# Another order of the seven products, split softmax steps, and folded scores cut straight from PSUM

## The edit

Four things are altered together.

- The two halves of the tokens swap roles in the seven products, so that their order is P1, P5, P3, P6, P7, P2, P4 at slots 6, 7, 8, 10, 11, 12, 13 from the chunk's first slot (before: P1, P2, P5, P6, P3, P7, P4 at 7, 10, 11, 12, 13, 14, 15). The mixing of factors, the cuts (`CUT_Y`), the folds, the `w_out` blocks and the stores follow this order.
- The softmax's maximum (`soft1`, VectorE) and exponential (`exp1`, ScalarE) become steps of their own. In rounds after the first they stand at slots 0, 1, 2, 3, and both score steps at slots 22 and 23 of the round before.
- The transposed second-softmax weights ("folded scores") are no longer copied to SBUF first: ScalarE writes `a_hi` from the PSUM bank, and VectorE subtracts `a_hi` from the same bank to write `a_lo`. Before, ScalarE copied the bank, then ScalarE made `a_hi` and GpSimd `a_lo` from the copy (VectorE the first `a_lo`). The bank is free when `a_lo` is written, no longer after the copy.
- The slots of the second softmax and of the weight work (`mix_wy`, `cut_wy`, `prep`, `store_w2`) move by some places.

```diff
-PRODUCTS_Y = ("P1", "P2", "P5", "P6", "P3", "P7", "P4")
-AT_Y = {"P1": 7, "P2": 10, "P5": 11, "P6": 12, "P3": 13, "P7": 14, "P4": 15}
+PRODUCTS_Y = ("P1", "P5", "P3", "P6", "P7", "P2", "P4")
+AT_Y = {"P1": 6, "P5": 7, "P3": 8, "P6": 10, "P7": 11, "P2": 12, "P4": 13}
+CUT_Y = {0: ((1, 3),), 1: ((1, 4),), 2: ((1, 5),), 3: ((1, 6),), 4: ((0, 0),), 6: ((0, 1),), 7: ((0, 2),)}
...
-            "turn2": (("at_kept", k2 + 1),),
+            "turn2": (("a_lo", k2 + 1),),
...
         if r == 0:
-            at[0].append(("scores1", 1, 0))
+            at[0] += ("scores1", 1, 0), ("scores1", 1, 1)
+            at[1] += ("soft1", 1, 0), ("soft1", 1, 1)
+            at[2] += ("exp1", 1, 0), ("exp1", 1, 1)
+        elif x < B:
+            at[0].append(("soft1", x, 0))
+            at[1].append(("exp1", x, 0))
+            at[2].append(("soft1", x, 1))
+            at[3].append(("exp1", x, 1))
         if r + 2 < B:
-            at[SLOTS - 1].append(("scores1", r + 2, 0))
+            at[22].append(("scores1", r + 2, 0))
+            at[23].append(("scores1", r + 2, 1))
...
-        if e == 3 and g < NY:
-            self.put("mix_y", g, 0)
-        if e == 7:
-            self.put("mix_y", g, 1)
-            self.put("mix_y", g, 2)
-            self.put("mix_y", g, 3)
-        for c in ((1, 2), (3, 4), (), (5,), (6,), (), (), ())[e] if g else ():
-            self.put("cut_y", g - 1, c)
-        if e == 4 and g < NY:
-            self.put("cut_y", g, 0)
+        if g < NY:
+            for k in {3: (0,), 5: (1,), 6: (2,), 7: (3,)}.get(e, ()):
+                self.put("mix_y", g, k)
+        for behind, c in CUT_Y.get(e, ()):
+            if 0 <= g - behind < NY:
+                self.put("cut_y", g - behind, c)
...
-    y_of = y[0], y12, y[1], y[4]
+    y_of = y12, y[0], y[2], y[5]
...
-                e.activation(a_raw[x % 2][:, :, at:min(at + n * P, S)], turned, ACT.Copy
-                             ).then_inc(sems["at_kept"], 1)
+                e.activation(a_hi[x % 2][:, :, at:min(at + n * P, S)], turned, ACT.Copy
+                             ).then_inc(sems["a_hi"], 1)
...
-            elif name == "cut_a":
-                x, n = args
-                q.wait_ge("gate_val", 2 * SLOTS * (x - 1))
-                q.wait_ge("at_kept", GROUPS * x + 2 + n)
-                tokens = slice(n * HALF, (n + 1) * HALF)
-                e.activation(a_hi[x % 2][:, :, tokens], a_raw[x % 2][:, :, tokens], ACT.Copy
-                             ).then_inc(sems["a_hi"], 1)
...
+            elif name == "cut_a":
+                x, g = args
+                k, n = GROUPS * x + g, len(tiles_of(g))
+                q.wait_ge("a_hi", k + 1)
+                at = 2 * g * P
+                tokens = slice(at, min(at + n * P, S))
+                bank_a = bank[turned_in[k] % NBANK][:, 0:KA * n * P].rearrange("p (k c) -> p k c", k=KA)
+                if g == GROUPS - 1:
+                    bank_a = bank_a[:, :, at - OVER:P]
+                e.tensor_tensor(a_lo[x % 2][:, :, tokens], bank_a, a_hi[x % 2][:, :, tokens].bitcast(F32), ALU.subtract
                                 ).then_inc(sems["a_lo"], 1)
```

More of the change, by code:

```diff
@@ L39 @@
 NY = B * CHUNKS
-PRODUCTS_Y = ("P1", "P2", "P5", "P6", "P3", "P7", "P4")
-AT_Y = {"P1": 7, "P2": 10, "P5": 11, "P6": 12, "P3": 13, "P7": 14, "P4": 15}
+PRODUCTS_Y = ("P1", "P5", "P3", "P6", "P7", "P2", "P4")
+AT_Y = {"P1": 6, "P5": 7, "P3": 8, "P6": 10, "P7": 11, "P2": 12, "P4": 13}
+CUT_Y = {0: ((1, 3),), 1: ((1, 4),), 2: ((1, 5),), 3: ((1, 6),), 4: ((0, 0),), 6: ((0, 1),), 7: ((0, 2),)}
 NY_W = 7 * CHUNKS
 RING_Y = 8
[L44 to L47, removed]
+MIXED_WY = ((1, 0, 0), (2, 0, 1), (3, 0, 2), (4, 0, 3), (8, 1, 0), (9, 1, 1), (10, 1, 2), (11, 1, 3),
+            (18, 2, 0), (20, 2, 1), (20, 2, 2), (22, 2, 3))
+MADE_WY = ((0, 0), (1, 5), (2, 6), (3, 1), (4, 2), (5, 3), (7, 4), (9, 7), (10, 8), (11, 9), (12, 12), (13, 13), (13, 10),
+           (15, 11), (17, 14), (20, 15), (21, 16), (23, 17), (23, 18), (24, 19), (25, 20))
 NF = DF2 // P
@@ L123, in head @@
         stage("scores1", 0, 0), stage("scores1", 0, 1)
-        stage("soft1", 0, 0), stage("soft1", 0, 1)
+        stage("soft1", 0, 0), stage("exp1", 0, 0), stage("soft1", 0, 1), stage("exp1", 0, 1)
         put("load_pk", 1)
@@ L135, in head @@
         self.build()
-        stage("back", 0, 2), stage("turn2", 0, 0), stage("exp2", 0, 2), stage("norm2", 0, 2), stage("turn2", 0, 1)
-        put("cut_a", 0, 0)
+        stage("back", 0, 2), stage("turn2", 0, 0), stage("exp2", 0, 2), put("cut_a", 0, 0)
+        stage("norm2", 0, 2), stage("turn2", 0, 1)
+        put("cut_a", 0, 1)
     def plan(self, r):
@@ L149, in plan @@
         if x < B:
-            for slot, name, g in ((0, "scores1", 1), (0, "soft1", 0), (0, "soft1", 1),
[5 rows of a table removed]
+            for slot, name, g in ((3, "turn1", 0), (3, "recip1", 0), (4, "turn1", 1), (4, "recip1", 1), (5, "pack", 0),
[4 rows of a table added]
                 at[slot].append((name, x, g))
@@ L160, in plan @@
                 at[9].append(("load_q", x + 1))
-            at[16].append(("cut_a", x, 0))
-            at[18].append(("cut_a", x, 1))
+            for g, slot in enumerate((15, 19, 21)):
+                at[slot].insert(0, ("cut_a", x, g))
         else:
@@ L174, in plan @@
         at[1].append(("load_w2", r))
-        for k, slot in enumerate((5, 5, 6, 6, 13, 14, 21) if r else (13, 14, 15, 21, 22, 22, 23)):
+        for k, slot in enumerate((5, 5, 6, 7, 13, 13, 15) if r else (15, 15, 16, 18, 20, 22, 23)):
             at[slot].append(("prep", r, k))
@@ L179, in plan @@
         if r:
-            at[22].append(("store_w2", r))
+            at[16].append(("store_w2", r))
         if r == 0:
-            at[0][:0] = ("turn2", 0, 2), ("cut_a", 0, 1)
-            at[6].append(("load_wy_raw", 1))
-            at[16].append(("load_wy_raw", 2))
+            at[0][:0] = ("turn2", 0, 2), ("cut_a", 0, 2)
+            at[4].append(("load_wy_raw", 1))
+            at[13].append(("load_wy_raw", 2))
         if r < 2:
@@ L200, in multiply_y @@
         if g % CHUNKS == CHUNKS - 1 and PRODUCTS_Y[c] in ("P7", "P4"):
-            self.late.append(("send_x3", g // CHUNKS, int(PRODUCTS_Y[c] == "P7")))
+            self.late.append(("send_x3", g // CHUNKS, int(PRODUCTS_Y[c] == "P4")))
     def after_hidden(self, s):
@@ L226, in round @@
         at = self.plan(r)
-        banked = ("scores1", "soft1", "turn1", "recip1", "pack", "pack_T", "scores2", "back", "exp2", "norm2", "turn2")
+        banked = ("scores1", "soft1", "exp1", "turn1", "recip1", "pack", "pack_T", "scores2", "back", "exp2", "norm2", "turn2")
         for slot in range(SLOTS):
@@ L290, in ramp @@
                 self.after_hidden(NY * CHUNK + 1)
-                self.multiply_y(NY - 1, 1)
-                self.after_hidden(NY * CHUNK + 3)
+                self.multiply_y(NY - 1, 2)
+                self.after_hidden(NY * CHUNK + 2)
             self.product(q, "P6")
@@ L304, in ramp @@
             else:
-                self.after_hidden(NY * CHUNK + 4)
-                self.multiply_y(NY - 1, 2)
+                self.after_hidden(NY * CHUNK + 3)
                 self.multiply_y(NY - 1, 3)
@@ L344 @@
 SEMS = ("s1 s1_kept max1 exp1 recip1 turned1 w_kept pack packed pack_T pp_ready s2 s2_kept back max2 centered2 exp2 "
-        "recip2 a_ready turned2 at_kept built g_hi g_lo a_hi a_lo gate_val tanh silu y_ready "
+        "recip2 a_ready turned2 built g_hi g_lo a_hi a_lo gate_val tanh silu y_ready "
         "mixed_y yh yl product_y kept_y sum_y const k_in0 k_in1 q_in0 q_in1 p_in0 p_in1 v_in w_raw0 w_raw1 x3_0 x3_1 x3_2 "
@@ L407, in program @@
         w_raw = ring("w_raw", 2, [P, NP, 2, BC], F32, one)
-        g_hi, g_lo, a_hi, a_raw, a_lo = [], [], [], [], []
+        g_hi, g_lo, a_hi, a_lo = [], [], [], []
         for n in range(2):
@@ L412, in program @@
             a_hi.append(sb(f"a_hi{n}", [P, KA, S], F32R, one))
-            for tiles, x in zip((a_raw, a_lo), sb_pair(f"a_lo{n}", [P, KA, S], one)):
-                tiles.append(x)
+            a_lo.append(sb(f"a_lo{n}", [P, KA, S], F32R, one))
         wy_mix, wy = ring_pair("wy", RING_Y, [P, 2, 2, 2 * P], one)
@@ L444, in program @@
             tiles.append(x)
+        turned_in = [j for name, *_, j in order.steps if name == "turn2"]
         last = order.last_banks % NBANK
@@ L499, in place_x3 @@
         def place_x3(r, h):
-            return (2, r + 1) if h else (r % 2, r // 2 + 1)
+            return (r % 2, r // 2 + 1) if h else (2, r + 1)
         def x3_sent(q):
@@ L525, in wy_block @@
             c = i % 7
-            return wy_raw[:, 2 * (c > 0):2 * (c > 0) + 2, 2 * P * (c > 1):2 * P * (c > 1) + 2 * P]
+            return wy_raw[:, 2 * (c > 4):2 * (c > 4) + 2, 2 * P * (c > 5):2 * P * (c > 5) + 2 * P]
         def attention_done(q):
@@ L650, in tensor @@
                         ps = take(j + w)
-                        q.wait_ge("a_lo", HALVES * r + n + 1)
```

(87 more changed lines are left out.)

## The computation

```python
def sm_attn(qq, kk, vv):
    s = scale * np.matmul(qq, kk.transpose(0, 1, 3, 2))
    a = np.exp(s - np.max(s, axis=-1, keepdims=True))
    a = a / (np.sum(a, axis=-1, keepdims=True) + 1e-09)
    return np.matmul(a, vv)
p_packed = sm_attn(p, k, v)               # 8 images, 8 heads, 576 tokens, 64
out = sm_attn(q, p_packed, p_packed)
x = out.transpose(0, 2, 1, 3).reshape(4608, 512)
g = x @ w_gate; val = x @ w_val           # 512 x 1536
x = (g * (1 / (1 + np.exp(-g))) * val) @ w_out
h = x @ w_in                              # 512 x 2048
y = np.where(h >= 1, h, np.where(h <= -1, 0, (h + 1) ** 2 / 4)) @ w_out2
```

## Where the time went without the edit

| | before |
|---|---|
| median of 3 runs | 1505.96 us (1503.1 to 1506.42) |
| profiled execution, its own time | 1506.05 us |
| its span | 1504.3 us, mean granted clock 0.995 |
| TensorE matmul busy | 1466.3 us, 97% |
| TensorE weight load busy | 1312.0 us, 87% |
| VectorE busy | 802.0 us, 53% |
| ScalarE busy | 783.8 us, 52% |
| GpSimd busy | 761.9 us, 51% |
| granted clock, 30 to 40 us and 90 to 100 us | 0.75 and 0.66 |

### One profiled run, no edit

The page is one execution under the profiler, slowest core; times in us unless marked ns, Lnnn a source line. Parts: engine busy times, 40 slices in busy tenths (PEclk is TensorE's granted clock), DMA queues, the critical chain, the costliest instruction groups (busy, mean ns, idle before and its releaser), DMA issues.

```text
span 1504.3 us, 26508 instructions
## 1 busy us (share of the span) xinstructions
PE 1466.3 (97%) x10232; PEld 1312.0 (87%) x10232; DVE 802.0 (53%) x1595; ACT 783.8 (52%) x1610; POOL 761.9 (51%) x833
## 2 busy tenths in 40 slices
PE   5999999999999999999999999999999999999999
PEld 3788888989898898998988898988889888889897
DVE  3777776767677676777733533342252343234222
ACT  3655545354444545535455655565565565556544
POOL 1587665667556565766544533434334344344342
PEclk9999999999999999999999999999999999999999
DMA  8959988797888977796583362453435336335341
GB/s 304 320 186 329 320 276 281 245 320 237 298 281 270 297 232 268 226 327 201 185 273 126 104 225 98 136 184 109 145 111 193 124 99 230 99 109 178 98 135 55
DMA packets 162765, 309.76 MB, mean 206 GB/s; under 512 B 14160, under 2 KB 102224, under 8 KB 162640
## 3 DMA queue, kind: packets, MB, share of 16 engines
q0 software_dynamic: 48240, 163.34, 33.5%
q1 hardware_dynamic: 114400, 144.72, 28.4%
HBM read 263.45 MB, written 44.56 MB: 205 GB/s over the span
## 4 chain that ended last, share of the span: by engine, by line
PE 89%; DVE 5%; ACT 3%; DMA 1%; issue 1%; POOL 1%; SPq 0%; DVEq 0%; ACTq 0%; POOLq 0%
PE bank L555 83%; PE bank L639 3%; ACT w L745 1%; PE bank L606 1%; DVE g_lo L955 1%; DMA wy_scratch<-wy 1%; PE bank L589 1%; PE bank L578 1%; DVE yl_raw L975 0%; DVE yl_raw L961 0%; PE bank L627 0%; ACT yh L817 0%; ACT g_hi L795 0%; DVE stat L901 0%; PE bank L616 0%
## 5 line engine op out<-in xcount | busy, mean ns | idle before, releaser
L1155 POOL TENSOR_TENSOR g3l<-g3l_raw,g3h 128x384 fp32r<-128x384 f32 x192 | 198.8, 1035 | 431.9 <-ACT g3h L875 431.5
L1041 DVE TENSOR_TENSOR total<-bank,kept 128x384 f32<-128x384 f32 x192 | 106.9, 557 | 469.2 <-PE bank L555 243.4
L555 PE MATMUL bank<-yh,wy 128*128 128x288 f32 x1344 | 298.0, 299 | 3.0 <-DVE x L995 1.2
L1110 POOL TENSOR_TENSOR yl<-yl_raw,yh 128x576 fp32r<-128x576 f32 x168 | 239.0, 1441 | 61.9 <-ACT yh L817 60.8
L555 PE MATMUL bank<-a_hi,g_hi 128*128 128x288 f32 x768 | 233.6, 304 | 17.2 <-DVE yl_raw L961 13.2
L555 PEld LDWEIGHTS bank<-yh,wy 128*128 128x128 f32 x1344 | 223.6, 188 | 17.9 <-issue 16.2
L555 PE MATMUL bank<-wo3h,g3l 128*128 128x512 f32 x576 | 227.8, 396 | 0.0
L555 PE MATMUL bank<-a_hi,g_lo 128*128 128x288 f32 x768 | 227.4, 296 | 0.0
L555 PE MATMUL bank<-xh,wi_lo 128*128 128x384 f32 x672 | 227.4, 338 | 0.0
L555 PE MATMUL bank<-xh,wi_hi 128*128 128x384 f32 x672 | 227.3, 338 | 0.0
L555 PE MATMUL bank<-a_lo,g_hi 128*128 128x288 f32 x768 | 227.2, 296 | 0.0
(11 more groups left out here) (96 smaller groups left out, 2587.6 us busy)
## 6 DMA issues: line engine op xcount, KB each, us to landing
wy<-wy_scratch POOLq DMA_DIRECT2D x147, 512.0 KB, 5.1
w_raw<-w_gate SPq DMA_DIRECT2D x48, 512.0 KB, 4.6
w_raw<-w_val SPq DMA_DIRECT2D x48, 512.0 KB, 6.1
wi_hi<-w_scratch POOLq DMA_DIRECT2D x47, 512.0 KB, 4.0
wi_lo<-w_scratch POOLq DMA_DIRECT2D x47, 512.0 KB, 4.7
wi_hi<-w_scratch POOLq DMA_DIRECT2D x47, 384.0 KB, 5.5
wi_lo<-w_scratch POOLq DMA_DIRECT2D x47, 384.0 KB, 5.9
wy_scratch<-wy SPq DMA_DIRECT2D x21, 512.0 KB, 4.3
```

The source lines that it names most:

```text
L555: done = e.matmul(out, a, b, start=first and c == 0, stop=last and c == n - 1, skip_group_check=again)
L1041: e.tensor_tensor(total[t % 2][:, :], sums[k != 1][:, 0:TT], kept[(0, 2, 1, 3)[k]][:, :], ALU.add).then_inc(sems["sum"], 1)
L1110: e.tensor_tensor(yl[c][:, :, :], y[c][:, :, :], yh[c][:, :, :].bitcast(F32), ALU.subtract).then_inc(sems["yl"], 1)
L1155: e.tensor_tensor(gl[t % GR][:, :], ramp_raw[t % GR][:, :], gh[t % GR][:, :].bitcast(F32), ALU.subtract).then_inc(sems["gl"], 1)
```

## Timing with the edit

The edit cost 1.6% of the run time.

The change made the kernel slower: 1529.55 us median (1526.56 to 1530.38, 4 runs) against 1505.53 us (1503.1 to 1506.42, 4 runs), a ratio of 1.0161 with a 95% interval of 1.0147 to 1.0176. The profiled execution took 1529.49 us, its span is 1527.7 us at a mean granted clock of 0.993.

A forecast was written before the change was run, and what follows sets the result against it. TensorE was taken as the bound, nearly always busy from 100 us on at clock 1.00, with only its waits to win. Savings of 7 + 2 + 0.5 = 9.5 us, less 2 us for new waits, gave 1498.5 us, range 1491 to 1507.

The forecast's parts named there:

- The step that failed: In later rounds, the new cut of the folded scores lies beside the path; VectorE gains three PSUM subtractions per round.
- The waits for the two exponentials: Softmax ahead of y: splitting two back-to-back exponentials (1.71 us) saves about 1.2 us in each of six rounds, 7 us.
- The start: Start of the kernel: 2 us less of the longer waits and 0.5 us from the cut of the folded scores.
- the first cut of the folded scores: At the start, a copy and a full cut leave the chain and a VectorE subtraction enters it, worth 0.5 us.
- the longer waits: TensorE's longer waits at the start, expected to shrink by 2 us.
- the denser products: The denser order of products brings new waits, for which 2 us of the gain was given back.
- The rival: P5 and P3 wait for GpSimd's cut, 0.5 us in each of 24 chunks, 12 us, giving 1509 us; slower had 0.13.

## Looking back

### Why the prediction was wrong

It forecast 1498.5 us, 7 us faster; measured was 1529.55 us, 24 us slower than before.

- **The step that failed** was the sentence that in later rounds the new cut of the folded scores lies beside the path. It counted the busy time of ScalarE, GpSimd and VectorE and left out the line of the diff that frees the bank of a transposed piece at `a_lo` instead of at the copy. VectorE work ahead of the subtraction it did name, but only at the start. Four banks go round among all steps; whatever stands ahead of the subtraction in VectorE's queue, a hidden step's two multiplications and a mix, now lies between TensorE and its next bank. Shown: TensorE waited 10.9 us for `a_lo` (1.6 of them for the first one, which it needed itself) and 13.5 us at the builds, 0.62, 0.62 and 1.81 us in one round. Behind three of the waits at the builds its granted clock fell to 0.50, where the prediction had 1.00 throughout, an estimated 5 us more. With the subtraction moved ahead of the hidden step in VectorE's order, nothing else altered, the kernel took 1502.69 us; with the old copy and cut put back, 1501.89 us. In both the clock stayed at 1.00 from 100 us on. The late release of this bank is the main cause, 27 us of the time. The new cut itself gains nothing that could be measured: with the bank freed in time it gives 1502.69 us, the old cut 1501.89 us.
- **The waits for the two exponentials, 7 us.** That step held. The prediction had the two softmax steps split up save 1.2 us in each of six rounds. TensorE's wait for y fell from 13.2 to 3.2 us, and with the old cut of the folded scores put back a round takes 87.3 us, where it took 88.6 before: 1.3 us a round. In the changed kernel it was hidden, since its rounds take 91.3 us in the mean.
- **The start, 2.5 us less.** The forecast was 0.5 us from the first cut of the folded scores and 2 us from the longer waits. The first is there: TensorE waits 1.64 us for the first `a_lo` in each of the four profiles with the new cut, and 2.37 to 2.60 us in the three with the old. The rest went the other way. With the old cut put back, the score step at the end of the second round still comes at 213.36 us, against 207.38 before; one score step moved ahead of it is 0.65 us of this. So about 5 us of start are lost, where the prediction gave back 2 us for the denser products, and the better rounds leave a gain of only 0.2% over the kernel before. What loses them, the moved weight work or the denser products, was not tried apart. Part of it goes with GpSimd's load: with the subtraction that frees the bank moved ahead, that score step comes at 212.91 us, and with GpSimd's subtraction for the mixed factors replaced by a filling with zeros besides, at 207.16 us. Part may be a load of `w_in` that stands in the chain with about 14 us in the changed kernel: ScalarE waits 4.9 us for it, and TensorE 2.7 us right behind. Its price was not tried.
- **The rival, 1509 us.** It had P5 and P3 wait for GpSimd's cut, now one slot ahead. None of TensorE's waits in the changed kernel is put down to GpSimd's cut. The side was right, the mechanism was not.
- **The other suspect**, VectorE's mixes running 1343 to 1655 ns instead of 750 to 1165, is real and second. With the old cut of the folded scores put back one group took even 1560 ns, and the kernel was 27.7 us faster. With GpSimd's subtraction replaced by zeros most mixes were fast and 1513.3 us was left; the same edit on top of the earlier subtraction took 1502.69 to 1492.76 us, on the kernel before 1504.84 to 1501.56. Whether those gains come from shorter mixes or from GpSimd's shorter queue is open, for the filling eases both.

### What to carry to other kernels

When a copy out of PSUM is saved, look at which instruction now releases the bank, and at what stands ahead of it in that engine's queue: a shorter chain of work can be a longer hold of a buffer that goes round. If the releasing instruction must change engine, put it ahead of work that nobody waits for; here that order alone was worth 26.9 us, while the copy saved was worth nothing that could be measured. An "issue" wait at an instruction that takes a buffer is worth laying beside the other engines' timelines: it ended with the subtraction that freed the bank.

### What the runs showed of the hardware

A VectorE operation with both inputs in SBUF stretches beside GpSimd's subtractions. After the change, timelines of VectorE and of GpSimd over one mix (L972, both inputs in SBUF); the shortest with the same operands took 0.759 us:

```profile
203.33 1.62 DVE L972 TENSOR_TENSOR yl_raw<-y,yl_raw 128x576 f32<-128x576 f32 x1
```

```profile
202.91 1.43 POOL L1106 TENSOR_TENSOR yl<-yl_raw,yh 128x576 fp32r<-128x576 f32 x1 [0.36 <-ACT yh L814]
```

GpSimd ends at 204.34 us, and the mix 0.61 us later, as if it had begun only little before. Beside two GpSimd operations of 2.54 us together, one mix took 3.01 us. The subtraction with one input in PSUM doesn't stretch: 677 ns in the median and 681 ns at most over the whole kernel, and 0.68 us also where a GpSimd subtraction of 1.23 us ran beside all but its end. The Trainium skill, page "SBUF — State Buffer", section "Who interferes with whom", says that a DVE instruction with two SBUF inputs contends with a GpSimd instruction that reads SBUF, not with one that only writes it; the trace agrees: with GpSimd only writing zeros the median of all three groups of mixes came down to 0.75 to 0.76 us, from 0.87 to 1.73 us. One that was still long, 2.75 us, ran beside a GpSimd subtraction of other weights.

From 100 us on TensorE's granted clock fell from 1.00 to 0.50 only behind some of the waits at the builds: three times after the change, for about 3.4 us each, and not once in the kernel before or in those that had these waits removed. Why behind these three and not behind the others, no run shows.
